# Score passes, w_out's sums and splits spread over other slots, and P1 one slot later

### Which function is being tuned?

```python
def sm_attn(qq, kk, vv):
    s = scale * np.matmul(qq, kk.transpose(0, 1, 3, 2))
    a = np.exp(s - np.max(s, axis=-1, keepdims=True))
    return np.matmul(a / (np.sum(a, axis=-1, keepdims=True) + 1e-09), vv)

# q, k, v: 8 batches x 8 heads x 576 rows x 64; p: 32 packing rows per head
p_packed = sm_attn(p, k, v)
x = sm_attn(q, p_packed, p_packed)             # then reshaped to 4608 x 512
g, val = x @ w_gate, x @ w_val                 # 512 -> 1536
y = g * (1 / (1 + np.exp(-g))) * val @ w_out   # 1536 -> 512
h = y @ w_in                                   # 512 -> 2048
r = np.where(h >= 1, h, np.where(h <= -1, 0, (h + 1) ** 2 / 4))
out = r @ w2_out                               # 2048 -> 512
```

### What does the change do?

The second half of the first scores moves from slot 1 to slot 0, the first half to the last slot of the round before, and both softmax steps with them from slot 1 to slot 0. `mix_wy` is cut into four single sums, which with the `cut_wy` steps have new slots, over the first 30 slots; the first round's `prep` steps move to later slots and their store to the next round. In the last round the steps that prepare the second layer's tokens (`mix_x`, `cut_x`, `cut_wo3`) have new slots. P1 of each chunk moves from slot 7 of its chunk to slot 0 of the next, where it stands behind that slot's `hidden` and stages.

```diff
-AT_Y = {"P1": 7, "P2": 10, "P5": 11, "P6": 12, "P3": 13, "P7": 14, "P4": 15}
+AT_Y = {"P1": 8, "P2": 10, "P5": 11, "P6": 12, "P3": 13, "P7": 14, "P4": 15}
-MADE_Y = (0, 1, 6, 2, 3, 4, 5)
+MIXED_WY = ((2, 0, 0), (3, 0, 1), (4, 0, 2), (5, 0, 3), (12, 1, 0), (13, 1, 1), (14, 1, 2), (15, 1, 3),
+            (20, 2, 0), (21, 2, 1), (24, 2, 2), (25, 2, 3))
+MADE_WY = ((2, 0), (3, 1), (4, 6), (5, 2), (6, 5), (7, 3), (10, 4), (11, 7), (13, 8), (14, 9), (15, 13), (18, 10),
+           (18, 11), (19, 12), (21, 14), (22, 15), (23, 16), (26, 17), (27, 18), (28, 19), (29, 20))
@@ plan(r)
+        if r == 0:
+            at[0].append(("scores1", 1, 0))
+        if r + 2 < B:
+            at[SLOTS - 1].append(("scores1", r + 2, 0))
-            for slot, name, g in ((0, "scores1", 0), (1, "scores1", 1), (1, "soft1", 0), (1, "soft1", 1),
+            for slot, name, g in ((0, "scores1", 1), (0, "soft1", 0), (0, "soft1", 1),
-            for k, slot in enumerate((2, 4, 6, 8)):
+            for k, slot in enumerate((2, 5, 5, 6)):
                 at[slot].append(("mix_x", 0, k))
-            for k, slot in enumerate((9, 10, 12, 14, 17, 18, 20)):
+            for k, slot in enumerate((10, 13, 14, 18, 20, 21, 22)):
                 at[slot - 1].append(("cut_x_hi", 0, k))
                 at[slot].append(("cut_x_lo", 0, k))
-                at[(13, 22)[c]].append(("cut_wo3", 0, c))
+                at[(11, 21)[c]].append(("cut_wo3", 0, c))
-        for k, slot in enumerate((5, 5, 6, 6, 13, 14, 21)):
+        for k, slot in enumerate((5, 5, 6, 6, 13, 14, 21) if r else (13, 14, 15, 21, 22, 22, 23)):
             at[slot].append(("prep", r, k))
-        at[22].append(("store_w2", r))
+        if r == 1:
+            at[0].append(("store_w2", 0))
+        if r:
+            at[22].append(("store_w2", r))
         if r == 0:
             at[0][:0] = ("turn2", 0, 2), ("cut_a", 0, 1)
-            at[0] += ("cut_wy", 0), ("cut_wy", 1)
-            at[1] += ("cut_wy", 6), ("mix_wy", 0)
-            at[3].append(("load_wy_raw", 1))
+            at[6].append(("load_wy_raw", 1))
             at[16].append(("load_wy_raw", 2))
-            at[14].append(("mix_wy", 1))
-            at[22].append(("mix_wy", 2))
-            for n, slot in enumerate((2, 3, 4, 5, 7, 9, 15, 16, 17, 18, 19, 20, 21, 23)):
-                at[slot].append(("cut_wy", 7 * ((n + 3) // 7) + MADE_Y[(n + 3) % 7]))
-        if r == 1:
-            for n in range(4):
-                at[n].insert(0, ("cut_wy", 14 + MADE_Y[3 + n]))
+        if r < 2:
+            for slot, m, k in MIXED_WY:
+                if slot // SLOTS == r:
+                    at[slot % SLOTS].append(("mix_wy", m, k))
+            for slot, i in MADE_WY:
+                if slot // SLOTS == r:
+                    at[slot % SLOTS].append(("cut_wy", i))
@@ ramp
         self.after_hidden(NY * CHUNK)
+        self.multiply_y(NY - 1, 0)
```

More of the change, by code:

```diff
@@ L507, in made_wy @@
         def made_wy(i):
-            return 7 * (i // 7) + MADE_Y.index(i % 7) + 1
+            return [n for _, n in MADE_WY].index(i) + 1
         def stored_wy(q, i):
@@ L778, in scalar @@
                     if 1 < c < 6:
-                        q.wait_ge("mixed_wy", 4 * (i // 7) + 4)
+                        q.wait_ge("mixed_wy", 4 * (i // 7) + (2, 4, 4, 3)[c - 2])
                     of = wy_mix[i % RING_Y][:, 1] if 1 < c < 6 else wy_block(i)
@@ L989, in vector @@
                 elif name == "mix_wy":
[L990 to L995, removed]
+                    m, k = args
+                    s2, s3, s4, s5 = [wy_mix[(7 * m + c) % RING_Y][:, 1] for c in (2, 3, 4, 5)]
+                    i = 7 * m + (2, 3, 5, 4)[k]
+                    if i >= RING_Y:
+                        q.wait_ge("product_y", multiplied((i - RING_Y) // 7, (i - RING_Y) % 7))
+                        stored_wy(q, i - RING_Y)
                     q.wait_ge("wy_raw", 16 * (m + 1))
@@ L998, in vector @@
                     a21 = wy_raw[:, 0:2, 2 * P:4 * P]
[L999 to L1004, removed]
+                    if k in (1, 3):
+                        q.wait_ge("mixed_wy", 4 * m + (1 if k == 1 else 2))
+                    to, of, with_, op = ((s2, a21, a22, ALU.add), (s3, s2, a11, ALU.subtract), (s5, a11, a21, ALU.subtract),
+                                         (s4, a12, s3, ALU.subtract))[k]
+                    e.tensor_tensor(to, of, with_, op).then_inc(sems["mixed_wy"], 1)
                 elif name == "cut_a" and args == [0, 0]:
@@ L1191, in sync @@
                     if m:
-                        q.wait_ge("wy_lo", 7 * m - 4)
+                        q.wait_ge("wy_lo", made_wy(7 * m - 1))
                         q.wait_ge("mixed_wy", 4 * m)
```

### What did one profiled run look like?

How to read it: one execution, slowest core, us unless ns; L and a number is a source line. 1 busy time by engine, 2 the same in 40 slices (tenths; PEclk the granted TensorE clock), 3 DMA queues, 4 the chain that set the end, 5 groups by cost and what they waited for, 6 DMA issues and landing times.

```text
span 1506.5 us, 26505 instructions
## 1 busy us (share of the span) xinstructions
PE 1467.3 (97%) x10232; PEld 1316.0 (87%) x10232; DVE 804.9 (53%) x1595; ACT 783.7 (52%) x1610; POOL 761.9 (51%) x833
## 2 busy tenths in 40 slices
PE   5998999999999999999999999999999999999999
PEld 3788889989898998998998888988888988889897
DVE  3777776767777676788733433342252343234222
ACT  3654445455444545535455655565565565556544
POOL 1667565657556564766554543434344334344342
PEclk9999999999999999999999999999999999999999
DMA  8948989697888968696574362353435336335241
GB/s 304 336 152 288 342 270 307 220 336 237 298 286 271 310 215 282 226 318 212 176 270 138 99 230 98 127 191 109 147 106 194 128 99 227 102 108 180 98 135 55
DMA packets 162765, 309.76 MB, mean 206 GB/s; under 512 B 14160, under 2 KB 102224, under 8 KB 162640
## 3 DMA queue, kind: packets, MB, share of 16 engines
q0 software_dynamic: 48240, 163.34, 33.0%
q1 hardware_dynamic: 114400, 144.72, 28.3%
HBM read 263.45 MB, written 44.56 MB: 204 GB/s over the span
## 4 chain that ended last, share of the span: by engine, by line
PE 92%; DVE 4%; ACT 2%; issue 1%; DMA 0%; SPq 0%; DVEq 0%; ACTq 0%
PE bank L547 86%; PE bank L631 3%; DVE g_lo L947 1%; PE bank L598 1%; PE bank L581 1%; PE bank L570 1%; ACT g_hi L787 1%; PE bank L619 0%; PE bank L608 0%; DVE xl L1023 0%; DMA k_in<-kT 0%; PE bank L561 0%; ACT yh L809 0%; DVE wy_raw L1004 0%; DVE x L987 0%
## 5 line engine op out<-in xcount | busy, mean ns | idle before, releaser
L1148 POOL TENSOR_TENSOR g3l<-g3l_raw,g3h 128x384 fp32r<-128x384 f32 x192 | 198.6, 1035 | 431.2 <-ACT g3h L867 430.9
L1034 DVE TENSOR_TENSOR total<-bank,kept 128x384 f32<-128x384 f32 x192 | 107.0, 557 | 469.9 <-PE bank L547 243.2
L547 PE MATMUL bank<-yh,wy 128*128 128x288 f32 x1344 | 299.7, 301 | 8.2 <-DVE x L987 8.0
L1103 POOL TENSOR_TENSOR yl<-yl_raw,yh 128x576 fp32r<-128x576 f32 x168 | 240.4, 1450 | 60.3 <-ACT yh L809 59.1
L547 PE MATMUL bank<-a_hi,g_hi 128*128 128x288 f32 x768 | 233.7, 304 | 9.8 <-DVE g_lo L947 5.7
L547 PEld LDWEIGHTS bank<-yh,wy 128*128 128x128 f32 x1344 | 225.2, 189 | 20.6 <-issue 20.0
L547 PE MATMUL bank<-wo3h,g3l 128*128 128x512 f32 x576 | 227.8, 396 | 0.0
L547 PE MATMUL bank<-a_hi,g_lo 128*128 128x288 f32 x768 | 227.7, 296 | 0.0
L547 PE MATMUL bank<-a_lo,g_hi 128*128 128x288 f32 x768 | 227.6, 296 | 0.0
L547 PE MATMUL bank<-xh,wi_lo 128*128 128x384 f32 x672 | 227.3, 338 | 0.0
L547 PE MATMUL bank<-xh,wi_hi 128*128 128x384 f32 x672 | 227.3, 338 | 0.0
(11 more groups left out here) (99 smaller groups left out, 2592.7 us busy)
## 6 DMA issues: line engine op xcount, KB each, us to landing
wy<-wy_scratch POOLq DMA_DIRECT2D x147, 512.0 KB, 5.0
w_raw<-w_gate SPq DMA_DIRECT2D x48, 512.0 KB, 4.6
w_raw<-w_val SPq DMA_DIRECT2D x48, 512.0 KB, 6.0
wi_hi<-w_scratch POOLq DMA_DIRECT2D x47, 512.0 KB, 3.9
wi_lo<-w_scratch POOLq DMA_DIRECT2D x47, 512.0 KB, 4.6
wi_hi<-w_scratch POOLq DMA_DIRECT2D x47, 384.0 KB, 5.5
wi_lo<-w_scratch POOLq DMA_DIRECT2D x47, 384.0 KB, 6.1
wy_scratch<-wy SPq DMA_DIRECT2D x21, 512.0 KB, 4.4
```

The costliest lines, as they stand in the source:

```text
L547: done = e.matmul(out, a, b, start=first and c == 0, stop=last and c == n - 1, skip_group_check=again)
L1034: e.tensor_tensor(total[t % 2][:, :], sums[k != 1][:, 0:TT], kept[(0, 2, 1, 3)[k]][:, :], ALU.add).then_inc(sems["sum"], 1)
L1103: e.tensor_tensor(yl[c][:, :, :], y[c][:, :, :], yh[c][:, :, :].bitcast(F32), ALU.subtract).then_inc(sems["yl"], 1)
L1148: e.tensor_tensor(gl[t % GR][:, :], ramp_raw[t % GR][:, :], gh[t % GR][:, :].bitcast(F32), ALU.subtract).then_inc(sems["gl"], 1)
```

### What were the times without the change?

| What | Before |
|---|---|
| time, median of 3 | 1507.05 us (1506.0 to 1509.06) |
| profiled execution, its time | 1508.33 us |
| profiled execution, its span | 1506.5 us |
| TensorE busy | 1467.3 us (97%) |
| VectorE busy | 804.9 us (53%) |
| ScalarE busy | 783.7 us (52%) |
| GpSimd busy | 761.9 us (51%) |

### Did it help?

New time over old: 1.0236, so slower.

| What | Measured |
|---|---|
| time after, median of 4 | 1541.72 us (1539.08 to 1548.06) |
| time before, median of 4 beside it | 1507.21 us (1506.0 to 1509.06) |
| ratio after to before | 1.0236, 95% interval 1.0221 to 1.0251: slower |
| profiled execution after, its time and span | 1539.08 us, 1537.3 us |

The account below looks back on a forecast made before the run. TensorE was taken to bound the kernel, idling 4.2 us in 400 in settled rounds, with only the opening loose. The terms 14 + 2 + 8 - 4 - 11 gave +9 us: 1516 us, from 1502 to 1528.

Parts of the forecast that it names:

- the late tanh: Slots 0, 8, 16: gate's tanh waits for the previous chunk's P1, idling TensorE; 14 us, plus 2 us for slot 16.
- two exponentials come ahead of the next tanh: Slot 0: first softmax on ScalarE delays the bank after; 1.3 us more in six rounds, 8 us.
- bank waits that vanish: Slot 1: bank waits that go when the scores leave this slot; 4 us taken back.
- 14 + 2 + 8 - 4: Late tanh in 13 places, slot 16 seven times, softmax delay in six rounds, less slot 1's vanished bank waits, in us.
- the opening: Opening: spreading sums, splits and preparation takes lumps from the chain and lessens the clock's drop; credited 11 us.
- The way to no loss that was named: ScalarE's and VectorE's slack hides most of the late tanh, opening returns 15 us: about 1499 us; faster had chance 0.18.

### Why was the prediction right in direction and too small?

**The main cause.** The kernel became 34.5 us slower (1507.21 to 1541.72 us) because P1 of a chunk now stands behind the next chunk's first hidden product on TensorE, while that product's tanh overwrites the tile that P1 still reads. ScalarE therefore starts the tanh only after P1; the PSUM bank it should release comes late, and TensorE waits for it in each round. With P1 as late but a spare tile of 128 x 288 for this tanh the kernel took 1505.52 us: the wait, not P1's place on TensorE, is worth the loss. With P1 back in its slot and the rest of the change kept it took 1504.87 us (0.9976 of before); with P1 moved alone, 1551.73 us (1.0277).

**Right: the mechanism and the pauses it gives.** The prediction let the late tanh, the first multiplication behind it and a handover (0.41 + 0.45 + 0.2 us) stop TensorE for 1.1 us behind the `hidden` products of slots 0 and 8 and for some 0.3 us behind that of slot 16; in front of slot 2, where two exponentials come ahead of the next tanh, it charged 4 us over six rounds, net of bank waits that vanish. The pauses recorded after the change are 0.99, 0.99 and 0.20 us (the handover took 0.13 us), and in front of slot 2 1.60 us against the old 0.93 us, 4.0 us in six rounds. That last agreement is partly luck: 1.29 us stand there with P1 back in its slot too, so most of this pause comes from the exponentials alone and not from the late tanh ahead of them.

**Wrong: the sum, +9 us (1516 us, at most 1528) where +34.5 us were measured.** A settled round was charged some 3.1 us (1.1 + 1.1 + 0.3 + 1.3 - 0.7); it became 6.1 us longer (87.96 to 94.06 us). In the two profiled executions the kernel lost 37.0 us behind slot 6 of the second round, where 20 were forecast for all rounds (14 + 2 + 8 - 4), and up to there it had gained 6.2 us, where 11 were forecast. Two terms were missing and one was mis-sized:

- *Missing: what a late ScalarE does to GpSimd, and GpSimd to VectorE.* The prediction put nothing for the engines behind ScalarE. Behind the waiting tanh ScalarE makes the high parts late, so GpSimd makes the low parts late and back to back, just when VectorE has to form a difference of two SBUF tiles in slot 19 (the first step of `mix_y`). That instruction took 4.76 us instead of the 1.92 us that it took there before, and `build` of slot 21 waited 1.79 us for VectorE in six rounds, 10.7 us. With the second split of the attention rows moved from slot 18 to slot 21, out of its way, the instruction took 1.42 us, the pause vanished and the kernel took 1532.05 us, 9.7 us less. This is the largest missing term. The fetch of a block of w_out that GpSimd issues behind P1, and so later too, adds to GpSimd's lateness; how much of the term is its doing was not isolated.
- *Missing: the restart.* The recorded pauses grew by 4.9 us a round (5.81 against 0.93), the round by 6.1. Of the 1.2 us left over, 0.3 us come with the new places of the scores: with P1 back the round grew by 0.6 us and its one pause by 0.36. The other 0.9 us come with the late P1: with P1 alone moved the round grew by 5.1 us and the pauses by 4.2. In the stream a matmul ends 0.13 us after the one before it (24 in 3.18 us of the chain), but the first one behind a pause is recorded with 0.40 us, 0.27 us more; four of the five new pauses end with such a matmul, an estimated 1.1 us. This is worked out from the rows and was not isolated.
- *Mis-sized: the opening.* It was credited with 11 us. With P1 back in its slot, slot 6 of the second round came 9.5 us earlier than before, so the spreading is worth nearly that; with P1 late 6.2 us remained. Where the other 3.3 us went is not shown: with the spare tile, which takes the tanh's wait away, the same point came only 5.9 us earlier than before (146.03 us), and with P1 alone moved 0.1 us later (152.07 us).

**The way to no loss that was named** (slack hides the late tanh) did not happen: ScalarE is busy half of the time over the run, but between P1's end and the next hidden product only its tanh and the multiplication behind it can release the bank. With P1 back in place the opening's gain was 9.5 us, yet the profiled execution ended only 6.7 us earlier (span 1499.8 against 1506.5 us; the medians differ by 2.7 us, 1504.87 against 1507.60 us beside it), because the spread scores make a settled round 0.6 us longer (88.58 us): the tanh of slot 1 then waits behind the exponentials.

The Trainium skill, page "Perfetto Trace Analysis", section "Optimization Strategy", says that the same gap repeating on an engine that should be saturated can mean that there is too little SBUF or PSUM for the next tile. The trace agrees: the pauses of 0.99 and 1.79 us came once or twice in each round, and a tile of 288 floats in a partition took them away.

### What carries over to other kernels?

When a step is moved on an in-order engine, look not only at what it waits for but at who waits for it to have read its operands: a tile that is reused in place turns a move of one slot into a wait of another engine, and if that engine releases the bank the moved step's own engine needs next, the wait comes back to it. A small buffer for the first writer can do as much as the right order of the steps: 1505.52 us with the spare tile here, 1504.87 us with P1 back in its slot. When an engine is made late, follow it through the engines that it feeds: the bunched work may hit a neighbour at a place that has nothing to do with the move.

### What did the runs show of the hardware?

VectorE's difference of two SBUF tiles (128 x 576, the first step of `mix_y` in slot 19) and GpSimd's splits of SBUF tiles do not run side by side here. In all six kernels, in the same round, the difference ended 0.62 or 0.63 us behind the end of a split: at 377.99 behind 377.36 us in the kernel before (recorded for 1.92 us), at 389.32 behind 388.70 us after (4.76 us), at 369.80 behind 369.18 us with P1 back in its slot (1.95 us), at 393.33 behind 392.70 us with P1 alone moved (4.76 us), at 385.88 behind 385.25 us with the attention rows' second split in slot 21 (1.42 us), at 374.23 behind 373.61 us with the spare tile (0.91 us). After the change a split was running when the difference is first recorded (until 384.74 us), and it was kept out over two more that started after it, with 0.55 and 0.52 us between the splits; with the attention rows' split in slot 21 there were 1.1 us until the next one, and it ran there, as it did in the 0.65 us between two splits of the kernel before. VectorE's multiplications with an operand in PSUM showed no such lengths (0.43 to 0.46 us everywhere).

The Trainium skill, page "SBUF — State Buffer", section "SBUF: two separate sides", says that VectorE with two SBUF inputs and GpSimd share one pair of ports under an exclusive lock, and that whichever starts first keeps it for its whole instruction. The trace agrees that the two exclude each other (4.76 against 0.76 us). It does not bear out that the first to start goes first: VectorE's instruction is recorded from 384.56 us and two splits that started at 385.29 and 387.26 us ended before it. Whether the recorded start is the moment at which it asks for the ports, these runs do not show.
